# Dense stage in groups of 512 rows, expert weights as pieces of one transfer, five one-hot tables by ScalarE

## The chip, the cores and the metric

The kernel runs on one core of one Trainium2 chip. The metric is the device time of one execution in microseconds (us). TensorE (PE) multiplies, VectorE (DVE) and ScalarE (ACT) work element by element, GpSimd (POOL) does small work and indirect transfers, SyncE (SP) issues transfers. All five run their own instruction streams and meet at semaphores.

## The reference

Three stages follow one another, all in float32.

```python
# 1. decayed linear attention, q, k, v, a: (4, 8, 768, 48)
new_re, new_im = ar * S_re - ai * S_im, ar * S_im + ai * S_re
S_re, S_im = new_re + kv, new_im            # kv = outer(k_t, v_t), for each t
y[:, :, t] = einsum('bhd,bhde->bhe', q_t, S_re)
# 2. expert layer: x (3072, 384), 8 experts of width 1024, one expert a row
e_idx = argmax(x @ w_gate + modality_bias[modality_id])
h = maximum(x[mask] @ w1[e], 0); out[mask] = gate_w * (h @ w2[e])
# 3. dense gated layer: width 1536
g = x @ w_gate2; return (g * sigmoid(g) * (x @ w_val)) @ w_out
```

## The kernel before

The first 270 us are the attention in chunks of 128 positions, and the router. Its rows of x (24 tiles of 128 rows, 384 columns) are scaled by the gate and stored.

**Sorting.** Every row gets a position in the order of its expert. Position = 128 x high part + low part. DVE writes 24 one-hot tables of the low part (`lo_onehot`, line 1287; 128x128, fp16), PE multiplies each with the one-hot of the high part (line 1997), and DVE copies the result as the list of row numbers, `sorted_id` (line 1289). POOL, which also zeroes a buffer just before, gathers the first four tiles of rows by this list (lines 603 and 605), then those of the later groups, and stores them sorted (lines 614 to 624).

**Expert stage, about 290 to 515 us.** Groups of up to 400 rows (`GE` = 384 + 16) belong to one expert each. There are 8 groups in this run, with 8 steps each. A step w takes one weight piece: 384 columns for the first product and 384 for the second. SP loads it by two transfers of 192 KB (lines 788 and 791): the w1 part as three runs of 512 bytes a partition, the w2 part as one run of 1536 bytes. Every matmul works on float32 split in a high and a low part, of which three products are formed: ACT writes the high part of the weights (line 1661), DVE subtracts it for the low part (`expert_low`, line 1308). PE does nine matmuls up (line 2034) and nine down (line 2047), 400 columns each. SP loads piece 4 only when the first gathers have landed, and piece 5 behind the rows of group 1, which wait for the store of the sorted rows. DVE makes the low parts of pieces 0 and 1 as soon as ACT has their high parts, right behind line 1289.

**Dense stage, from about 516 us.** The rows go in 8 groups of 384 (`TG` = 3 tiles). Each group has 12 steps, one for each 128 columns of the inner width. A step w consists of
- `gv(w)`, line 2083: 3 x 3 x 2 = 18 matmuls with the group's rows as the moving operand, into PSUM bank w%2 (gate) and 2 + w%2 (value);
- the sigmoid by ACT (line 1743), then on DVE two multiplications (lines 1366, 1367), the high part (line 1372) and the low part (line 1373);
- `dn(w)`, line 2095: for each of the three tiles three matmuls of 384 columns into bank 4 + tile.

PE's order is gv(w), dn(w - 1), gv(w + 1), dn(w). Behind the last step of a group ACT copies the tiles (line 1750), and POOL scatters them to the output by `sorted_id` (line 639). In steps 5, 7 and 9 DVE splits the next group's rows (lines 1356, 1357), which SP has loaded in transposed form from `yT_scratch`. The first group's rows are loaded as soon as the stores that reach into them have landed (`s_need`), and split behind the last expert step.

One arena, `group_work`, holds the expert stage's buffers; the dense stage reuses its parts, and `xT_parts` and `act_parts` as well, at other widths.

Of the kernel before, what the change touches and what calls it, by code (L numbers as in the profile page):

```python
# [5 lines left out]
def build(nc, q, k, v, a_re, a_im, q_rows, k_rows, v_rows, a_re_rows, a_im_rows, modality_id, moe_w_gate, modality_bias, w1, w2,  # L6
          w_gate, w_val, w_out, out):
    F32 = mybir.dt.float32
# [7 lines left out]
    ds = bass.ds  # L16
# [33 lines left out]
    GE = GW + EXTRA  # L50
    MG = NG + NE - 1
# [12 lines left out]
    ID_AT = VOTE_AT + 8  # L64

# [7 lines left out]
    with ctx:  # L73
# [20 lines left out]
        def carver(region):  # L94
            taken = [0]

            def carve(*dims):
# [8 lines left out]
                if len(dims) == 1:  # L106
# [25 lines left out]
        halves = arena[:, ONEHOT_AT:ONEHOT_AT + NT * (P + 2 * NT) // 2].bitcast(F16)  # L132
# [82 lines left out]

        we_p = ph("expert_parts", [P, SLOTS, 2, PIECE], F32R)
        x_p = ph("xT_parts", [P, 2, 2, KC, GE], F32R)
        act_p = ph("act_parts", [P, 2, 2, GE], F32R)
# [83 lines left out]
        s_hi = sem("position_hi_onehot_ready")  # L302
        s_lo = sem("position_lo_onehot_ready")
        s_ids = sem("sorted_ids_in_psum")
# [72 lines left out]

        def prepared_ahead(w):
            return w + AHEAD < MG * FC and (w // FC != NG - 1 or (w + AHEAD) // FC == NG - 1)

        def down_done(eng, w):
            g, f = divmod(w, FFC)
            if f == FFC - 1:
                eng.wait_ge(s_ot, TG * (g + 1))
            else:
                eng.wait_ge(s_o, w - g + 1)
# [4 lines left out]
        def x_tile(slot, i):  # L391
            return xg[:, slot, i] if i < TG else xg_last[:, slot]

        w1_v = w1.rearrange("e (k p) f -> p e k f", p=P)
        w2_v = w2.rearrange("e (c p) d -> p e c d", p=P)
# [43 lines left out]
        def _(pool):  # L439
# [167 lines left out]
            for t in range(1, NG):  # L607
# [9 lines left out]
                if t == 1:  # L617
                    for i in range(TG):
                        pool.wait_ge(s_xf[i], 16)
                    pool.dma_start(xs_dram[0:GW, :].rearrange("(i p) d -> p i d", p=P), xg[:, 0]).then_inc(s_xs0, 16)  # L620
# [7 lines left out]
            link(nc.gpsimd.tensor_scalar(begin[:, 0:MG], tab[0:1, 1, 0:MG], float(GW), 16.0, ALU.is_lt, ALU.mult))  # L628
# [6 lines left out]
            for g in range(NG):  # L635
                for i in range(TG):
                    t = g * TG + i
# [6 lines left out]
        def _(sp):  # L644
# [137 lines left out]
            def load_weights(w, e):  # L782
                t, f = divmod(w, FC)

                if w >= RAW:
                    sp.wait_ge(s_wl, w - RAW + 1)
                at = w_raw[:, w % RAW]
                sp.dma_start(at[:, 0:KC * P].rearrange("p (k f) -> p k f", k=KC),
                             w1_v[:, ds(e, 1), :, f * P:(f + 1) * P].rearrange("p o k f -> p (o k) f")
                             ).then_inc(s_wr[w % RAW], 16)  # L790
                sp.dma_start(at[:, KC * P:PIECE],
                             w2_v[:, ds(e, 1), f, :].rearrange("p o d -> p (o d)")).then_inc(s_wr[w % RAW], 16)

            def load_rows(t):
# [4 lines left out]
                if t >= 2:  # L799
                    sp.wait_ge(s_xTp, KC * (t - 1))  # L800
                    after(sp, s_xl[t % 2], 32 * ((t - 1) // 2))
                sp.dma_start(xg[:, t % 2], xs_dram[ds(first, GW), :].rearrange("(i p) d -> p i d", p=P)
# [1332 lines left out]
```

## Time and profile before

| | us |
|---|---|
| median of 3 runs | 985.26 (984.2 to 986.14) |
| profiled execution | 984.72 |
| its span | 983.0 |
| PE busy | 922.0 (94%) |
| DVE busy | 560.0 (57%) |
| ACT busy | 376.2 (38%) |
| POOL busy | 185.4 (19%) |

A record of a matmul runs from its start to a modelled end, and the records overlap; the distance between starts is what one costs in a row of them. Idle time of an engine costs only where the engine that ends last waits for it. Times stand from the span's start. The mean granted clock of TensorE was 0.984 of full speed.

### The profile page before, as it was taken

The page shows a single profiled execution, that of the slowest core. Times are in us where ns is not written, and L with a number is a line of the kernel's source. Part 1 is how long each engine was busy: PE and PEld are TensorE (multiplying, and loading weights), DVE is VectorE, ACT ScalarE, POOL GpSimd, SP SyncE. Part 2 cuts the span into 40 slices and gives each one's busy share as a digit, 9 for nine tenths or more (in the row PEclk, how much of TensorE's full clock was granted, in tenths as well). Part 3 has the DMA queues.
Part 4 walks back from the last instruction along what each step waited for, and adds up shares of the span by engine and source line. Part 5 has one row for each costly group of instructions (what it writes and reads, how often), then busy time and mean ns, then how long its engine had stood idle before and what let it go on. Part 6 is the DMA issues. An engine that isn't in the chain of part 4 may idle for free.

```text
span 983.0 us, 15493 instructions
## 1 busy us (share of the span) xinstructions
PE 922.0 (94%) x5986; PEld 880.3 (90%) x5986; DVE 560.0 (57%) x960; ACT 376.2 (38%) x538; POOL 185.4 (19%) x207
## 2 busy tenths in 40 slices
PE   2699999999959999999999999999999999999996
PEld 0577888888849999999999999999999999999995
DVE  6999787755555666666654544444454544445442
ACT  8998897846343444444441111111111111111111
POOL 7236253532753111100000010100101010010101
PEclk9899999999959999999999999999999999999999
DMA  5555432120368987766511010100001010000000
GB/s 176 140 184 162 85 98 67 33 59 3 129 215 279 327 245 239 239 193 190 172 48 51 1 49 1 49 1 25 25 2 47 1 49 1 25 25 1 25 1 24
DMA packets 94262, 90.57 MB, mean 92 GB/s; under 512 B 27599, under 2 KB 89311, under 8 KB 94180
## 3 DMA queue, kind: packets, MB, share of 16 engines
q1 hardware_dynamic: 83044, 62.92, 21.5%
q0 software_dynamic: 4288, 14.18, 4.2%
q10 hardware_dynamic: 6848, 12.39, 3.8%
q8 instruction: 50, 0.82, 0.3%
q14 instruction: 32, 0.26, 0.1%
HBM read 69.72 MB, written 19.72 MB: 91 GB/s over the span
## 4 chain that ended last, share of the span: by engine, by line
PE 86%; ACT 5%; DVE 2%; issue 2%; DMA 2%; POOL 1%; SPq 0%; POOLq 0%; ACTq 0%; DVEq 0%
PE psum L2083 30%; PE psum L2095 15%; PE psum L2034 10%; PE psum L2047 10%; PE psum L1786 4%; PE psum L1795 4%; PE psum L1831 2%; PE psum L1776 2%; PE psum L1812 2%; PE psum L1834 2%; PE psum L1765 1%; PE psum L1767 1%; ACT L1384 1%; PE psum L2004 1%; DMA group_work<-in_w 1%
## 5 line engine op out<-in xcount | busy, mean ns | idle before, releaser
L2083 PE MATMUL psum<-xT_parts,w_parts 128*128 128x384 f32 x1728 | 318.5, 337 | 1.5 <-DVE xT_parts L1357 1.5
L2083 PEld LDWEIGHTS psum<-xT_parts,w_parts 128*128 128x128 f32 x1728 | 303.9, 188 | 1.8 <-issue 1.8
L1366 DVE TENSOR_TENSOR group_work<-group_work,psum 128x384 f32<-128x384 f32 x96 | 53.3, 555 | 234.9 <-ACT group_work L1743 234.9
L1743 ACT ACTIVATE group_work<-psum 128x384 f32<-128x384 f32 x96 | 47.2, 492 | 364.1 <-PE psum L2083 359.6
L2095 PE MATMUL psum<-w_parts,act_parts 128*128 128x384 f32 x864 | 168.0, 338 | 1.6 <-DVE act_parts L1373 1.6
L2095 PEld LDWEIGHTS psum<-w_parts,act_parts 128*128 128x128 f32 x864 | 152.3, 188 | 4.3 <-DVE act_parts L1373 4.3
L639 POOL DMA_INDIRECT out<-group_work,sorted_id x24 | 23.4, 977 | 535.3 <-ACT group_work L1750 530.4
L2034 PE MATMUL psum<-xT_parts,expert_parts 128*128 128x400 f32 x576 | 118.3, 350 | 1.3 <-DVE expert_parts L1308 1.3
L2047 PE MATMUL psum<-act_parts,expert_parts 128*128 128x400 f32 x576 | 114.9, 343 | 0.0
L2034 PEld LDWEIGHTS psum<-xT_parts,expert_parts 128*128 128x128 f32 x576 | 104.9, 190 | 1.6 <-DVE expert_parts L1308 1.4
L2047 PEld LDWEIGHTS psum<-act_parts,expert_parts 128*128 128x128 f32 x576 | 104.9, 188 | 0.2
L1313 DVE SCALAR_TENSOR_TENSOR act_parts<-psum,act_parts 128x400 fp32r<-128x400 f32 x64 | 36.8, 575 | 68.4 <-ACT act_parts L1682 68.3
L1682 ACT ACTIVATE act_parts<-psum 128x400 fp32r<-128x400 f32 x64 | 32.3, 505 | 113.4 <-PE psum L2034 113.4
L1308 DVE TENSOR_TENSOR expert_parts<-group_work,expert_parts 128x768 fp32r<-128x768 f32 x64 | 61.3, 958 | 14.9 <-ACT expert_parts L1661 14.9
L1462 ACT ACTIVATE arena<-psum 128x1024 f32<-128x1024 f32 x48 | 49.1, 1024 | 28.9 <-PE psum L1786 28.7
L1661 ACT ACTIVATE expert_parts<-group_work 128x768 fp32r<-128x768 f32 x64 | 53.7, 838 | 8.8 <-DMA group_work<-in_w 8.8
L1373 DVE TENSOR_TENSOR act_parts<-group_work,act_parts 128x384 fp32r<-128x384 f32 x96 | 53.7, 559 | 3.3
L1367 DVE TENSOR_TENSOR group_work<-group_work,psum 128x384 f32<-128x384 f32 x96 | 53.2, 554 | 3.3
L1786 PE MATMUL psum<-ident,arena 128*128 128x128 f32 x384 | 53.5, 284 | 1.0 <-ACT arena L1462 1.0
L947 DVE TENSOR_TENSOR arena<-psum,causal 128x512 f32<-128x512 f32 x48 | 33.0, 688 | 37.1 <-PE psum L1795 36.8
L1795 PE MATMUL psum<-arena 128*128 128x128 f32 x384 | 53.0, 282 | 1.1 <-ACT arena L1462 1.1
L1786 PEld LDWEIGHTS psum<-ident,arena 128*128 128x128 f32 x384 | 43.1, 144 | 9.9 <-issue 9.3
(201 smaller groups left out, 1055.2 us busy)
## 6 DMA issues: line engine op xcount, KB each, us to landing
group_work<-in_w SPq DMA_DIRECT2D x128, 192.0 KB, 3.4
yT_scratch<-group_work ACTq DMA_DIRECT2D x8, 600.0 KB, 6.0
arena<-in_q_rows SPq DMA_DIRECT2D x24, 192.0 KB, 3.6
arena<-in_k_rows SPq DMA_DIRECT2D x24, 192.0 KB, 3.9
arena<-in_v_rows SPq DMA_DIRECT2D x24, 192.0 KB, 3.7
x_scratch<-x_all SPq DMA_DIRECT2D x24, 192.0 KB, 1.9
group_work<-yT_scratch SPq DMA_DIRECT2D x8, 576.0 KB, 3.8
xs_scratch<-group_work POOLq DMA_DIRECT2D x7, 576.0 KB, 4.9
```

Source lines behind the costliest of these rows:

```text
L1308: nc.vector.tensor_tensor(low, w_raw[:, w % RAW], high.bitcast(F32), ALU.subtract).then_inc(s_wl, 1)
L1366: link(nc.vector.tensor_tensor(sig[:, w % 2, :], sig[:, w % 2, :], psum[:, w % 2, 0:GW], ALU.mult))
L1367: link(nc.vector.tensor_tensor(sig[:, w % 2, :], sig[:, w % 2, :], psum[:, 2 + w % 2, 0:GW], ALU.mult))
L1373: nc.vector.tensor_tensor(low, sig[:, w % 2], high.bitcast(F32), ALU.subtract).then_inc(s_act, 1)
L1462: nc.scalar.activation(qkT[:, u % 3], psum[:, 2:4, :], ACT.Copy).then_inc(c_tev, 1)
L1661: nc.scalar.activation(we_p[:, w % SLOTS, 0], w_raw[:, w % RAW], ACT.Copy).then_inc(s_wh, 1)
L1786: last = nc.tensor.transpose(psum[:, 2 + j, hh * P:(hh + 1) * P], qk_nat[:, n % 3, j, HG * g + hh, :], ident[:])
L1795: last = nc.tensor.matmul(psum[:, 4 + u % 2, at], qkT[:, u % 3, 1, at], qkT[:, u % 3, 0, at], start=True, stop=True)
L2034: last = nc.tensor.matmul(psum[:, w % 2, 0:GE], we_p[:, w % SLOTS, i, k * P:(k + 1) * P], x_p[:, j, x_slot(t), k, :], start=(k == n == 0), ...
L2047: last = nc.tensor.matmul(psum[:, 4 + k, 0:GE], we_p[:, w % SLOTS, i, at:at + P], act_p[:, j, w % 2], start=(f == n == 0), stop=(f == FC - ...
L2083: last = nc.tensor.matmul(psum[:, b, 0:GW], wt[:, i, k, f * P:(f + 1) * P], x_p[:, j, g % 2, k, 0:GW], start=(k == n == 0), stop=(k == KC ...
L2095: last = nc.tensor.matmul(psum[:, 4 + i, 0:DM], act_p[:, a, w % 2, i * P:(i + 1) * P], w_o_p[:, c, f, :], start=(f == n == 0), stop=(f == ...
```

## The change

1. The host lays the expert weights out as pieces: for each expert and each 128 inner columns, 128 partitions with 768 numbers in a row. SP loads a piece by one transfer, and ACT waits for one transfer instead of two.
2. The dense stage has 6 groups of 512 rows (`TD` = 4 tiles, `WD` = 512) instead of 8 of 384. gv has 512 columns, dn four tiles a step in banks 4 to 7. Copies, scatters and the loads of rows follow.
3. The buffers of both stages get places of their own: the rows and parts of even and odd expert groups are separate tensors, as are the dense stage's. The first dense load additionally waits until the rows of group 6 are transposed. Of the conditional groups (none runs here) the rows always use slot 1.
4. The last five one-hot tables (t = 19 to 23) are made by ACT, by two operations each: |low - lane|, then relu(1 - that). The low part of the position is computed two DVE operations earlier, and the tables stand ahead of ACT's table load for the sigmoid.
5. DVE waits, before the low parts of pieces 0 and 1, for the gather of the second tile.

```diff
+    TD = 4
+    ND = NT // TD
+    WD = TD * P
+    LO_ACT = NT - 5
...
+        lo_off = halves[:, NT * (P + 2 * NT):].rearrange("p (i l) -> p i l", i=2)
...
+        w_raw = st_sb("expert_raw", [P, RAW, PIECE])
+        x_p_0 = st_sb("xT_parts_0", [P, 2, KC, GE], F32R)
+        xg_0 = st_sb("x_rows_0", [P, TG, DM])
...
+        xd_0 = ph("dense_xT_parts_0", [P, 2, KC, WD], F32R)
+        yT_in = ph("dense_yT", [P, KC, WD])
...
+        xd_1 = ph("dense_xT_parts_1", [P, 2, KC, WD], F32R)
+        act_d = ph("dense_act_parts", [P, 2, 2, WD], F32R)
...
-                sp.dma_start(at[:, 0:KC * P].rearrange("p (k f) -> p k f", k=KC),
-                             w1_v[:, ds(e, 1), :, f * P:(f + 1) * P].rearrange("p o k f -> p (o k) f")
-                             ).then_inc(s_wr[w % RAW], 16)
-                sp.dma_start(at[:, KC * P:PIECE],
-                             w2_v[:, ds(e, 1), f, :].rearrange("p o d -> p (o d)")).then_inc(s_wr[w % RAW], 16)
+                sp.dma_start(w_raw[:, w % RAW], w_pieces[ds(e, 1), f].rearrange("o p n -> p (o n)")).then_inc(s_wr[w % RAW], 16)
...
             sp.wait_ge(s_yst, needed)
-            sp.dma_start(yT_in, yT_dram[:, 0:GW].rearrange("(k p) n -> p k n", p=P)).then_inc(s_gl0, 16)
+            sp.wait_ge(s_xTp, KC * (NG - 1))
+            sp.dma_start(yT_in[:], yT_dram[:, 0:WD].rearrange("(k p) n -> p k n", p=P)).then_inc(s_gl0, 16)
...
+            nc.vector.scalar_tensor_tensor(pos_lo[:], pos_hi[:], -float(P), pos[:, 0], ALU.mult, ALU.add).then_inc(s_pl, 1)
             link(nc.vector.tensor_tensor(hi_onehot, pos_hi[:].unsqueeze(1).to_broadcast([P, NT, NT]), tile_iota[:],
                                          ALU.is_equal))
...
-            for t in range(NT):
+            dve.wait_ge(s_pl, 1)
+            for t in range(LO_ACT):
                 nc.vector.tensor_scalar(lo_onehot[:, t], lane[:], pos_lo[:, t:t + 1], None, ALU.is_equal).then_inc(s_lo, 1)
...
+            dve.wait_ge(s_xf[1], 16)
             for w in range(AHEAD):
                 expert_low(w)
...
+            act_e.wait_ge(s_pl, 1)
+            for t in range(LO_ACT, NT):
+                slot = lo_off[:, t % 2]
+                after(act_e, s_loa, t - LO_ACT - 1)
+                nc.scalar.activation(slot, lane[:], ACT.Abs, scale=-1.0, bias=pos_lo[:, t:t + 1]).then_inc(s_off, 1)
+                act_e.wait_ge(s_off, t - LO_ACT + 1)
+                nc.scalar.activation(lo_onehot[:, t], slot, ACT.Relu, scale=-1.0, bias=1.0).then_inc(s_loa, 1)
             nc.scalar.preload_act_table_set("sigmoid_and_others")
...
-                            last = nc.tensor.matmul(psum[:, b, 0:GW], wt[:, i, k, f * P:(f + 1) * P],
-                                                    x_p[:, j, g % 2, k, 0:GW], start=(k == n == 0),
+                            last = nc.tensor.matmul(psum[:, b, :], wt[:, i, k, f * P:(f + 1) * P],
+                                                    xd[g % 2][:, j, k], start=(k == n == 0),
...
-                for i in range(TG):
+                for i in range(TD):
                     if f == 0 and g > 0:
-                        pe.wait_ge(s_ob, (g - 1) * TG + i + 1)
+                        pe.wait_ge(s_ob, (g - 1) * TD + i + 1)
```

## Rows read from the trace of the kernel before

**Rows 1.** Page part 4, the chain that ended last: shares of the span by engine.

```profile
PE 86%; ACT 5%; DVE 2%; issue 2%; DMA 2%; POOL 1%; SPq 0%; POOLq 0%; ACTq 0%; DVEq 0%
```

**Rows 2.** Page part 5, costliest groups: count, then busy us, mean ns, idle before.

```profile
L2083 PE MATMUL psum<-xT_parts,w_parts 128*128 128x384 f32 x1728 | 318.5, 337 | 1.5 <-DVE xT_parts L1357 1.5
...
L1366 DVE TENSOR_TENSOR group_work<-group_work,psum 128x384 f32<-128x384 f32 x96 | 53.3, 555 | 234.9 <-ACT group_work L1743 234.9
...
L1373 DVE TENSOR_TENSOR act_parts<-group_work,act_parts 128x384 fp32r<-128x384 f32 x96 | 53.7, 559 | 3.3
...
L947 DVE TENSOR_TENSOR arena<-psum,causal 128x512 f32<-128x512 f32 x48 | 33.0, 688 | 37.1 <-PE psum L1795 36.8
```

**Rows 3.** Windows, 528 to 576 us: busy of each engine, granted clock, DMA share, GB/s.

```profile
528.00:576.00 48.00, 48.00 (x275) 48.00 (x274) 22.76 (x46) 4.92 (x10) 0.00 (x0) 1.00 0.05 13
```

**Rows 4.** Timeline, dense stage, end of group 0: start us, us, instructions, [idle before].

```profile
567.50 3.34 PE L2083 MATMUL psum<-xT_parts,w_parts 128*128 128x384 f32 x18
570.67 1.74 PE L2095 MATMUL psum<-w_parts,act_parts 128*128 128x384 f32 x9
...
572.25 3.30 PE L2083 MATMUL psum<-xT_parts,w_parts 128*128 128x384 f32 x18
575.39 1.74 PE L2095 MATMUL psum<-w_parts,act_parts 128*128 128x384 f32 x9
...
577.55 0.48 ACT L1743 ACTIVATE group_work<-psum 128x384 f32<-128x384 f32 x1
...
580.30 1.85 PE L2095 MATMUL psum<-w_parts,act_parts 128*128 128x384 f32 x9
```

**Rows 5.** Timeline of PE, expert stage, 340 to 354 us.

```profile
340.73 1.80 PE L2034 MATMUL psum<-xT_parts,expert_parts 128*128 128x400 f32 x9
...
353.83 1.79 PE L2034 MATMUL psum<-xT_parts,expert_parts 128*128 128x400 f32 x9
```

**Rows 6.** Timeline, start of the dense stage.

```profile
516.05 6.60 PE L2083 MATMUL psum<-xT_parts,w_parts 128*128 128x384 f32 x36 [1.46 <-DVE xT_parts L1357]
520.38 0.49 ACT L1743 ACTIVATE group_work<-psum 128x384 f32<-128x384 f32 x1 [4.58 <-DMA yT_scratch<-group_work]
...
523.09 1.85 PE L2095 MATMUL psum<-w_parts,act_parts 128*128 128x384 f32 x9 [0.45 <-DVE act_parts L1373]
```

**Rows 7.** Groups of ACT with shapes kept apart: busy us, mean ns, idle before.

```profile
L1467 ACT ACTIVATE arena<-psum 128x512 f32<-128x512 f32 x24 | 14.3, 596 | 8.9 <-PE psum L1834 7.3 <-PE psum L1831 1.0
...
L1478 ACT ACTIVATE rt<-rt 128x128 f32<-128x128 f32 x1 | 0.3, 309 | 0.0
```

**Rows 8.** Groups of DVE with shapes kept apart.

```profile
L1372 DVE CAST act_parts<-group_work 128x384 fp32r<-128x384 f32 x96 | 34.6, 360 | 3.3
```

**Rows 9.** Timeline, end of the kernel: first and last of three scatters.

```profile
974.42 0.97 POOL L639 DMA_INDIRECT out<-group_work,sorted_id  x1 [51.66 <-ACT group_work L1750]
...
976.97 0.96 POOL L639 DMA_INDIRECT out<-group_work,sorted_id  x1 [0.30 <-issue]
```

**Rows 10.** Timeline, 276 to 309 us: tables, gathers, first weights, fifth weight piece.

```profile
276.17 4.34 DVE L1287 TENSOR_SCALAR arena<-lane,pos_lo 128x128 f16<-128x128 f16 x24
...
279.70 1.08 PE L1997 MATMUL psum<-arena 128*128 128x24 f16 x8 [0.34 <-DVE arena L1287]
...
281.06 0.96 DVE L1308 TENSOR_TENSOR expert_parts<-group_work,expert_parts 128x768 fp32r<-128x768 f32 x1
281.91 1.23 POOL L603 DMA_INDIRECT group_work<-x_scratch,sorted_id  x1 [2.32 <-DVE sorted_id L1289]
283.44 1.53 POOL L603 DMA_INDIRECT group_work<-x_scratch,sorted_id  x1 [0.30 <-issue]
...
286.53 0.87 POOL L603 DMA_INDIRECT group_work<-x_scratch,sorted_id  x1 [0.30 <-issue]
...
308.37 1.91 PE L2034 MATMUL psum<-xT_parts,expert_parts 128*128 128x400 f32 x9 [1.30 <-DVE expert_parts L1308]
```

**Rows 11.** Chain of waits in order of time: the transfer before 306.5 us.

```profile
301.09 5.37 DMA group_work<-in_w
```

More of the change, by code:

```diff
@@ L633, in _ @@
             nc.gpsimd.tensor_copy(tab[0:1, 3, 0:1], begin[:, 0:1]).then_inc(s_need, 1)
-            for g in range(NG):
-                for i in range(TG):
-                    t = g * TG + i
+            for g in range(ND):
+                for i in range(TD):
+                    t = g * TD + i
                     pool.wait_ge(s_ob, t + 1)
@@ L849, in _ @@
             sp.sem_inc(s_yall, 1)
-            for g in range(1, NG):
+            for g in range(1, ND):
                 load_group_yT(g)
             for i in range(2):
-                sp.wait_ge(s_out[i], 16 * TG * (NG // 2))
+                sp.wait_ge(s_out[i], 16 * TD * (ND // 2))
         @block.vector
@@ L1360, in _ @@
             more_groups(dve, total, NG, NG, group)
-            for g in range(NG):
+            for g in range(ND):
                 for f in range(FFC):
@@ L1734, in _ @@
             more_groups(act_e, total, NG, NG, group)
-            for g in range(NG):
+            for g in range(ND):
                 for f in range(FFC):
@@ L2001, in transpose_rows @@
                 at = psum[:, x_bank(t, k), i * P:min((i + 1) * P, GE)]
-                rows = x_tile(t % 2, i)[:, k * P:(k + 1) * P]
+                rows = x_tile(x_slot(t), i)[:, k * P:(k + 1) * P]
                 if i < TG:
@@ L2090, in dn @@
                 pe.wait_ge(s_act, w + 1)
-                for i in range(TG):
+                for i in range(TD):
                     if f == 0 and g > 0:
-                        pe.wait_ge(s_ob, (g - 1) * TG + i + 1)
+                        pe.wait_ge(s_ob, (g - 1) * TD + i + 1)
                     for n, (a, c) in enumerate(PRODUCTS):
-                        last = nc.tensor.matmul(psum[:, 4 + i, 0:DM], act_p[:, a, w % 2, i * P:(i + 1) * P],
+                        last = nc.tensor.matmul(psum[:, 4 + i, 0:DM], act_d[:, a, w % 2, i * P:(i + 1) * P],
                                                 w_o_p[:, c, f, :], start=(f == n == 0),
@@ L2099, in dn @@
                         last.then_inc(s_ot, 1)
-                    elif i == TG - 1:
+                    elif i == TD - 1:
                         last.then_inc(s_o, 1)
             pe.wait_ge(s_ws, DP)
-            for w in range(NG * FFC + 1):
+            for w in range(ND * FFC + 1):
                 g, f = divmod(w, FFC)
-                if w < NG * FFC:
+                if w < ND * FFC:
                     gv(w)
```

115 lines of the change are left out of this document (66 added, 49 removed).

## The prediction

> **What bounds the kernel now.** I read the chain of waits first: TensorE (PE) holds 86% of it [rows 1], so an edit elsewhere counts only where PE waits for it. Then the costliest groups: the largest single group is the gate and value products of the dense stage, 1728 matmuls of 384 columns [rows 2]. The windows say how tight that stage is: between 528 and 576 us PE is busy for all 48 us, at a granted clock of 1.00 (2.4 GHz), while VectorE (DVE) works 22.76 us and ScalarE (ACT) 4.92 us [rows 3]. So only the number and size of the matmuls, and the places where their row breaks, can change it. The reader is to see two such places in the timeline, behind each group of twelve steps and at the stage's first down products [rows 4, 6], and a third one before the stage, at 308.37 [rows 10].
>
> **The price of a matmul.** The record of one (337 ns) is its latency; the price is the distance of starts. In group 0, 18 gate and value matmuls take 570.67 - 567.50 = 3.17 us, or 176.1 ns each; in group 1, 575.39 - 572.25 = 3.14, or 174.4; nine down matmuls take 1.58, or 175.6 [rows 4]. 384 columns at 2.4 GHz are 160 ns, so 14.4 to 16.1 ns are left, mean 15.3. Is this a share or a fixed part? The expert stage has 400 columns: from 340.73 to 353.83 lie four steps of 18, so 13.10/72 = 181.9 ns; less 166.7 that leaves 15.2 [rows 5]. Sixteen more columns cost 6.6 ns, what the clock alone gives. I take it as fixed: 213.3 + 15.3 = 228.6 ns for 512 columns. No row has 512 columns on PE. The bounds are 213.3 (bare columns) and 175.3 x 512/384 = 233.7 (all in proportion); I take 228.6 because the only two sizes that show the slope agree with it.
>
> The Trainium skill (TensorE: Matmul & The Clock Gate, Back-to-back issue gap) gives N/2.4 + 2.5 ns for an isolated gap of a warm array. The trace has some 13 ns more at both sizes, so it does not agree here. By that rule 512 columns would be 215.8 ns, which is close to the rival "bare columns" below.
>
> **Dense stage, groups of 512 rows.** Steps fall from 8 x 12 = 96 to 6 x 12 = 72, gate and value matmuls from 1728 to 1296. Down matmuls stay 864 (12 a step, still 384 columns). I count from the first gate matmul (516.05) to the end of the last gate and value step.
> - Gate and value: 1728 x 175.3 = 302.9 us becomes 1296 x 228.6 = 296.3: -6.6.
> - Down products in that stretch: 94 x 9 = 846 become 70 x 12 = 840, the rest lies in the tail: 6 x 0.176 = -1.0.
> - Group ends: at 576.97 ends the last down product of group 0 (575.39 + 1.58); its last tile is copied by ACT, then comes the sigmoid (577.55), four DVE operations, and the next down product at 580.30, 0.19 after the gate step is through (576.97 + 3.14); its nine then take 1.85 instead of 1.74 [rows 4]. So 0.30 each, seven times: 2.1. After: sigmoid from 480 [rows 4] to 596 ns [rows 7], two products from PSUM from 555 to 688 each [rows 2], the cast from 360 to 360 x 512/384 = 480 at most [rows 8], the subtraction from 559 to about 690 (as the PSUM one). The chain grows from 3.33 to about 3.33 + 0.12 + 0.27 + 0.12 + 0.13 = 3.97 us, the gate step that covers it from 3.14 to 18 x 0.2286 = 4.11. No stall is left, with 0.14 to spare; if it were short by as much again, it would cost under 0.2 x 5 = 1.0. -2.1.
> - Stage start: two gate steps are through at 516.05 + 6.34 = 522.39, the down product begins at 523.09, because the sigmoid began only at 520.38 [rows 6]. What holds ACT there is behind its store of the last expert group and does not grow. After, the sigmoid can run at 520.4, the chain ends at 520.4 + 0.6 + 2.6 + 0.1 = 523.7, two gate steps end at 516.05 + 8.23 = 524.28. -0.7. The three first splits grow by 0.25 each, yet the first is ready long before 516.05, where PE starts after its own branch.
> - In a step of 4.11 + 2.11 = 6.22 us DVE has about 2.6 us, with a split 3.8; ACT 0.6. Neither becomes late.
> - Tail: after the last gate step PE waits for the chain, +0.57 by the sizes above. Then the output tiles go one by one: copies by ACT keep pace with PE (0.49 to 0.53), POOL takes (976.97 - 974.42)/2 = 1.27 us for each scatter [rows 9], and there are four instead of three behind the last products: +1.27. Together +1.8.
> - The new wait of SP for the transposes of group 6 stands before the first load of the dense input; they are through more than 50 us earlier. The first load may now need two stores instead of one; both are over 100 us old.
> Sum: -6.6 - 1.0 - 2.1 - 0.7 + 1.8 = -8.6 us. With 213.3 or 233.7 ns a matmul it would be -28.4 or -2.0.
>
> **Five one-hot tables by ACT.** DVE makes 24 tables from 276.17 in 4.34 us (0.18 each); PE is behind it, and from 279.70 needs 1.08 us for its last eight products, about 0.13 each [rows 10]. Nineteen tables end some 0.9 us earlier, but then PE must still do the last products at its own rate, so at least 5 x 0.13 remain: gain 0.2 (0 to 0.9). ACT makes its five with two operations each; nearest row 309 ns for 128x128 [rows 7]: 5 x 2 x 0.33 = 3.3 us from about 275.6 (where ACT has scaled the last rows), done at 278.9, while PE asks after 279.6. Its table load of 1.3 us moves behind them to 280.2, where the first weight piece lands anyway. If ACT were late, that piece has 8 us of cover before the first expert matmul. The position remainder moved ahead of two DVE operations only swaps places.
>
> **First weight splits behind the second tile.** POOL issues four gathers. Undisturbed one takes 0.87 to 0.95 with 0.30 between; the first begins only at 281.91, as DVE's subtraction (281.06 + 0.96) ends, and takes 1.23; the second, under the second subtraction, 1.53 [rows 10]. That is 0.6 + 0.3 + 0.6 = 1.5 us. Once the subtractions wait for the second tile (about 285.2) they meet the fourth gather and the first of the next group instead, whose chain (gather, store, row load) gates weight piece 5. So 1.5 is the most for the gathers ahead and 0.5 the likely part for that chain; a loss of 0.5 is the lower end.
>
> The Trainium skill (SBUF — State Buffer, Who interferes with whom) says that a tensor_tensor with two SBUF inputs blocks only GpSimd's reads, and infers that descriptor generation needs writes. By that rule the subtractions would not disturb the gathers, and this edit would be worth 0. The row of 1.53 us speaks against the rule; one row only.
>
> **Pieces of one transfer.** 128 weight loads become 64 of 3072 bytes a partition. At steady state nobody waits for them. The exception is the chain at 301.09: a piece lands 5.37 us after its second issue, and PE, idle 1.30 us, begins at 308.37 [rows 10, 11]. One issue less is 0.6 us, fewer and longer packets perhaps 0.5 more, but the queue is full there, so I count 0.6 together with what follows from the earlier chain. The step at 308.37 moves by 0.2 + 0.5 + 0.6 = 1.3 us in all (bounds: +0.5 to -3.3, all of the 1.5 + 0.9 and most of the idle 1.30, less overlap).
>
> **Sum.** -8.6 - 1.3 = -9.9. The profiled execution took 984.72 (span 983.0), which gives 974.8; the median shown is 0.54 higher, which gives 975.4. I predict 975.2.
>
> **Rivals.**
> 1. The extra per matmul is a share of its columns: 233.7 ns. For: only two near sizes show the slope. Against: both leave 15.2 to 15.3. Gate and value products then save nothing; -9.9 + 6.6 = -3.3, 981.9. Chance 0.12.
> 2. The fixed part hides behind longer streams: 213.3 ns. Against: 400 columns hide none of it. -9.9 - 19.8, about 955. Chance 0.03.
> 3. Slower: a product that fills its whole bank pays the fixed part twice when the next one accumulates into the same bank: 228.6 + 15.3 = 243.9 ns, 1296 x 15.3 = +19.8, about 995. It decides from 228.6 + 9900/1296 = 236.2 ns on. For: no matmul here fills a bank. Against: ACT and DVE handle 512 columns at the plain slope. Chance 0.05.
> 4. The early edits do nothing or harm (up to +0.5): the dense part alone gives 976.6 to 977. It is inside the likeliest case.
> The likeliest case has 0.80 and its own range, from 1.5 ns a matmul either way (1.9 us) and the early bounds, is 971.5 to 978.5. The range that holds 8 in 10 takes in part of rival 1: 970.5 to 981.0. A measurement here tells about 0.2% (2 us) from no change. Faster by more: 0.80 + 0.03 + most of rival 1, some 0.90; within 0.2%: 0.05; slower: 0.05.
>
> **What would show it.** Right: 18 gate matmuls in 4.11 us by their starts, no idle time of PE at the five group ends, six such groups, four scatters at the end, PE's last gate step over near 960 less the early gain. The first gather at about 281 with 0.95 us, 19 tables on DVE, the step of 308.37 near 307. Wrong: 4.21 us a step (rival 1), 3.84 (rival 2), 4.25 or more (rival 3), or the down products waiting in each group's first step.

## The result and the profile after

The changed kernel takes 981.22 us (median of 17 runs, 979.08 to 984.34) against 985.10 (17 runs) before: ratio 0.9965, 95% interval 0.9953 to 0.9976, that is 3.9 us. Forecast were 975.2 us and a range of 970.5 to 981.0. It is faster, but by 39% of what was forecast. The profiled execution took 980.17 us, span 978.4, against 984.72 and 983.0.

The costliest groups of the changed kernel, page part 5 (count, busy us, mean ns, idle before), against [rows 2]:

```profile
L2120 PE MATMUL psum<-dense_xT_parts,w_parts 128*128 128x512 f32 x1296 | 313.3, 395 | 1.7 <-DVE dense_xT_parts L1384 1.7
L1393 DVE TENSOR_TENSOR dense_act<-dense_act,psum 128x512 f32<-128x512 f32 x72 | 49.5, 688 | 250.4 <-ACT dense_act L1777 250.4
L1777 ACT ACTIVATE dense_act<-psum 128x512 f32<-128x512 f32 x72 | 43.2, 600 | 366.8 <-PE psum L2120 366.8
L2132 PE MATMUL psum<-w_parts,dense_act_parts 128*128 128x384 f32 x864 | 163.9, 338 | 1.2 <-DVE dense_act_parts L1400 1.2
```

A quarter fewer gate and value matmuls, yet their busy time went only from 318.5 to 313.3 us. Below, the timeline of two steps of the dense stage, and of the end of its first group, against [rows 4]:

```profile
524.34 4.36 PE L2120 MATMUL psum<-dense_xT_parts,w_parts 128*128 128x512 f32 x18
528.54 2.27 PE L2132 MATMUL psum<-w_parts,dense_act_parts 128*128 128x384 f32 x12
...
530.65 4.34 PE L2120 MATMUL psum<-dense_xT_parts,w_parts 128*128 128x512 f32 x18
534.84 2.27 PE L2132 MATMUL psum<-w_parts,dense_act_parts 128*128 128x384 f32 x12
...
593.69 4.34 PE L2120 MATMUL psum<-dense_xT_parts,w_parts 128*128 128x512 f32 x18
...
597.87 2.27 PE L2132 MATMUL psum<-w_parts,dense_act_parts 128*128 128x384 f32 x12
```

18 matmuls of 512 columns take 528.54 - 524.34 = 4.20 us and 534.84 - 530.65 = 4.19, so 233.1 ns each (over all steps behind the first two the mean is 4.190 us, 232.8 ns). The twelve down matmuls take 2.11 us, 175.8 each, as before. At the group end the next down products begin at 597.87 = 593.69 + 4.18: no stall.

Start and end of the stage, same view, against [rows 6, 9]:

```profile
513.78 8.61 PE L2120 MATMUL psum<-dense_xT_parts,w_parts 128*128 128x512 f32 x36 [1.74 <-DVE dense_xT_parts L1384]
518.25 0.60 ACT L1777 ACTIVATE dense_act<-psum 128x512 f32<-128x512 f32 x1 [5.00 <-PE psum L2120]
...
522.23 2.27 PE L2132 MATMUL psum<-w_parts,dense_act_parts 128*128 128x384 f32 x12
...
966.93 2.39 PE L2132 MATMUL psum<-w_parts,dense_act_parts 128*128 128x384 f32 x12 [1.20 <-DVE dense_act_parts L1400]
...
968.60 0.97 POOL L664 DMA_INDIRECT out<-dense_out,sorted_id  x1 [67.62 <-ACT dense_out L1784]
...
972.42 0.97 POOL L664 DMA_INDIRECT out<-dense_out,sorted_id  x1 [0.30 <-issue]
```

The way to the first expert step, against [rows 10]:

```profile
274.50 3.67 DVE L1313 TENSOR_SCALAR arena<-lane,pos_lo 128x128 f16<-128x128 f16 x19
...
278.70 0.18 DVE L1315 TENSOR_SCALAR sorted_id<-psum 128x24 uint32<-128x24 f32 x1 [0.53 <-PE psum L2034]
...
279.81 1.24 POOL L628 DMA_INDIRECT x_rows<-x_scratch,sorted_id  x1 [1.73 <-DVE sorted_id L1315]
281.34 0.96 POOL L628 DMA_INDIRECT x_rows<-x_scratch,sorted_id  x1 [0.30 <-issue]
...
284.54 1.83 DVE L1334 TENSOR_TENSOR expert_parts<-expert_raw,expert_parts 128x768 fp32r<-128x768 f32 x2 [5.66 <-DMA x_rows<-x_scratch,sorted_id]
285.03 1.33 POOL L630 DMA_INDIRECT x_last_rows<-x_scratch,sorted_id  x1 [0.31 <-issue]
...
305.68 1.90 PE L2071 MATMUL psum<-xT_parts,expert_parts 128*128 128x400 f32 x9 [0.86 <-DVE expert_parts L1334]
```

POOL's first gather still begins 0.93 us after the list and still takes 1.24, though DVE does nothing then.

To add the stages up I count each profile from one DVE instruction, the one that writes `pos_hi`, which all kernels here have. "Step 5" is the first matmul of weight piece 5, "last gate" the start of the down products behind the last gate step.

| us | before | changed | again | third | e2 | e3 | e4 | e6 | e7 | e8 | e9 |
|---|---|---|---|---|---|---|---|---|---|---|---|
| `pos_hi` at | 274.88 | 273.33 | 274.91 | 276.64 | 273.33 | 272.87 | 274.96 | 273.30 | 273.39 | 273.07 | 274.74 |
| list, from there | 5.93 | 5.37 | 5.38 | 5.37 | 5.38 | 5.37 | 5.26 | 5.82 | 5.81 | 5.38 | 5.37 |
| first expert step | 15.43 | 14.36 | 14.34 | 14.41 | 14.31 | 14.82 | 14.73 | 15.58 | 14.76 | 14.32 | 14.35 |
| clock back at 2.4 GHz | 18.41 | 18.09 | 19.43 | 18.43 | 17.72 | 19.07 | 18.61 | 21.52 | 18.67 | 19.16 | 18.28 |
| low part of piece 5 ready | 33.44 | 32.30 | 31.60 | 31.63 | 31.07 | 32.63 | 33.44 | 33.43 | 31.45 | 28.88 | 31.25 |
| step 5 | 33.49 | 32.35 | 31.98 | 31.68 | 31.19 | 32.68 | 33.50 | 33.61 | 31.87 | 31.85 | 31.43 |
| PE idle before step 5 | 1.30 | 0.86 | none | none | none | 0.49 | 1.53 | none | none | none | none |
| step 5 to dense stage | 207.68 | 208.10 | 208.14 | 207.87 | 207.80 | 207.89 | 208.01 | 208.20 | 208.31 | 208.28 | 207.90 |
| dense stage to last gate | 453.82 | 449.67 | 449.64 | 449.65 | 455.31 | 449.70 | 449.67 | 449.69 | 451.16 | 451.24 | 449.81 |
| last gate to end | 13.13 | 14.95 | 14.93 | 14.97 | 13.17 | 14.96 | 14.96 | 14.99 | 14.98 | 14.96 | 13.52 |

"Clock back" is where the granted clock, which fell to 0.50 some 2 us ahead of `pos_hi`, returns to 1.00. "None" is under 0.15 us.

The three profiles of the changed kernel (first, "again", "third") reach `pos_hi` at 273.33, 274.91 and 276.64, in code that the change does not touch. So the 1.55 us by which its first profile is ahead there is chance. The rest of that pair of profiles: -1.1 up to step 5, +0.4 up to the dense stage, -4.15 in it, +1.8 behind it, together -3.0. Counted the same way, "again" comes to -3.4 and "third" to -3.9. Step 5 begins when PE is through with the steps before it and the low part of piece 5 is there, and the rows on the idle time say which of the two came last: the piece before the change, in e3, in e4 and in the first profile of the changed kernel; PE's own pace in the others (in "third" the two coincide). That pace hangs on the clock: in e6, for one, it stays at 1.2 GHz for 5.9 us behind the first expert step, in the kernel before for 3.0.

### The profile page after: what moved, and what is told of

Same layout as the page of the kernel before. It is cut to its first block, busy times and chain, and to the rows that moved or that the text cites. A ratio compares the mean times of both kernels' runs of the same rounds, so it can differ in the third digit from the quotient of the medians.

```text
span 978.4 us, 14262 instructions
## 1 busy us (share of the span) xinstructions
PE 916.6 (94%) x5554; PEld 820.2 (84%) x5554; DVE 542.8 (55%) x847; ACT 375.2 (38%) x524; POOL 185.7 (19%) x207
## 4 chain that ended last, share of the span: by engine, by line
PE 85%; ACT 6%; issue 3%; DVE 2%; DMA 2%; POOL 1%; SPq 0%; POOLq 0%; ACTq 0%; DVEq 0%
PE psum L2120 31%; PE psum L2132 15%; PE psum L2071 10%; PE psum L2084 10%; PE psum L1820 4%; PE psum L1829 4%; PE psum L1865 2%; PE psum L1810 2%; PE psum L1846 2%; PE psum L1868 2%; PE psum L1799 2%; PE psum L1801 1%; ACT L1411 1%; ACT arena L1489 1%; PE psum L2041 1%
## 5 line engine op out<-in xcount | busy, mean ns | idle before, releaser
L2120 PE MATMUL psum<-dense_xT_parts,w_parts 128*128 128x512 f32 x1296 | 313.3, 395 | 1.7 <-DVE dense_xT_parts L1384 1.7
L2120 PEld LDWEIGHTS psum<-dense_xT_parts,w_parts 128*128 128x128 f32 x1296 | 242.8, 188 | 53.7 <-issue 2.0
L1393 DVE TENSOR_TENSOR dense_act<-dense_act,psum 128x512 f32<-128x512 f32 x72 | 49.5, 688 | 250.4 <-ACT dense_act L1777 250.4
L1777 ACT ACTIVATE dense_act<-psum 128x512 f32<-128x512 f32 x72 | 43.2, 600 | 366.8 <-PE psum L2120 366.8
L2132 PE MATMUL psum<-w_parts,dense_act_parts 128*128 128x384 f32 x864 | 163.9, 338 | 1.2 <-DVE dense_act_parts L1400 1.2
L2132 PEld LDWEIGHTS psum<-w_parts,dense_act_parts 128*128 128x128 f32 x864 | 153.5, 188 | 8.0 <-DVE dense_act_parts L1400 1.5
L664 POOL DMA_INDIRECT out<-dense_out,sorted_id x24 | 25.2, 1051 | 531.7 <-ACT dense_out L1784 527.7
L2071 PE MATMUL psum<-xT_parts,expert_parts 128*128 128x400 f32 x576 | 118.6, 351 | 0.9 <-DVE expert_parts L1334 0.9
L1334 DVE TENSOR_TENSOR expert_parts<-expert_raw,expert_parts 128x768 fp32r<-128x768 f32 x64 | 61.3, 959 | 19.0 <-ACT expert_parts L1688 13.4
L1688 ACT ACTIVATE expert_parts<-expert_raw 128x768 fp32r<-128x768 f32 x64 | 53.7, 839 | 4.2 <-DMA expert_raw<-in_w_pieces 4.1
L1400 DVE TENSOR_TENSOR dense_act_parts<-dense_act,dense_act_parts 128x512 fp32r<-128x512 f32 x72 | 49.9, 693 | 2.5
L1394 DVE TENSOR_TENSOR dense_act<-dense_act,psum 128x512 f32<-128x512 f32 x72 | 49.4, 686 | 2.5
```

The costliest lines, as they stand in the source:

```text
L1334: nc.vector.tensor_tensor(low, w_raw[:, w % RAW], high.bitcast(F32), ALU.subtract).then_inc(s_wl, 1)
L1393: link(nc.vector.tensor_tensor(sig[:, w % 2, :], sig[:, w % 2, :], psum[:, w % 2, :], ALU.mult))
L1394: link(nc.vector.tensor_tensor(sig[:, w % 2, :], sig[:, w % 2, :], psum[:, 2 + w % 2, :], ALU.mult))
L1400: nc.vector.tensor_tensor(low, sig[:, w % 2], high.bitcast(F32), ALU.subtract).then_inc(s_act, 1)
L1688: nc.scalar.activation(we_p[:, w % SLOTS, 0], w_raw[:, w % RAW], ACT.Copy).then_inc(s_wh, 1)
L2071: last = nc.tensor.matmul(psum[:, w % 2, 0:GE], we_p[:, w % SLOTS, i, k * P:(k + 1) * P], x_p[x_slot(t)][:, j, k], start=(k == n == 0), st ...
```

## The experiments

Each median stands beside one of the kernel before, taken on the same chip at the same time; e1 to e4 are one such series, e5 to e8 a second, e9 to e11 a third. Medians of different series are compared by their ratios to the kernel before. The ratios are those of the record and need not be the quotient of the medians. e1 and e10 were run once each, for their traces. A "-" line in a diff is of the changed kernel, unless another is named.

**e1: what a column costs.** Nine runs of 64 matmuls ahead of the dense stage; `w_b` and `x_b` are bfloat16 copies of the same numbers.

```diff
+            for n in (512, 384, 256, 128, 448):
+                for r in range(64):
+                    nc.tensor.matmul(psum[:, 7, 0:n], w_p[:, 0, r % 2 * P:(r % 2 + 1) * P], xd[0][:, 0, 0, 0:n],
+                                     start=r == 0, stop=r == 63)
+            for r in range(64):
+                nc.tensor.matmul(psum[:, 2 + r % 2, :], w_p[:, 0, r % 2 * P:(r % 2 + 1) * P], xd[0][:, 0, 0], start=True, stop=True)
+            for n in (512, 384, 256):
+                for r in range(64):
+                    nc.tensor.matmul(psum[:, 7, 0:n], w_b[:, r % 2 * P:(r % 2 + 1) * P], x_b[:, 0:n],
+                                     start=r == 0, stop=r == 63)
```

> The changed kernel with nine runs of 64 extra matmuls ahead of the dense stage, DVE and ACT idle: float32 (split form) of 512, 384, 256, 128 and 448 columns into one bank, 512 alternating between two banks, then 512, 384 and 256 columns of bfloat16. Theory A (after the result): a column costs 0.4516 ns and a matmul 1.9 ns besides, at any width, so 512 gives 233, 448 gives 204, 384 gives 175, 256 gives 117.5. Rival B, the prediction's: 15.3 ns fixed, and a surcharge of 4.5 ns only where the bank is full: 512 gives 233 in one bank, 448 gives 202.0, 384 gives 175, 256 gives 122.0; if the surcharge is for coming back to the same bank, the alternating banks give 228.6. Whose surcharge is it: if that of the array, bfloat16 gives 233 and 175 as well; if that of float32 operands, bfloat16 comes near the bare columns, 216 and 162. If it is the work of DVE and ACT beside PE, all of them come near the bare columns here. The extra matmuls lengthen the kernel by some 105 us.

Groups of PE in that stretch with shapes kept apart, and then its timeline (start, length):

```profile
L2151 PE MATMUL psum<-dense_xT_parts,w_parts 128*128 128x512 f32 x64 | 15.1, 396 | 1.7 <-DVE gap L1392 1.7
L2154 PE MATMUL psum<-dense_xT_parts,w_parts 128*128 128x512 f32 x64 | 15.1, 395 | 0.0
L2157 PE MATMUL psum<-gap 128*128 128x512 bf16 x64 | 14.0, 379 | 0.0
L2151 PE MATMUL psum<-dense_xT_parts,w_parts 128*128 128x448 f32 x64 | 13.3, 367 | 0.0
L2151 PE MATMUL psum<-dense_xT_parts,w_parts 128*128 128x384 f32 x64 | 11.4, 338 | 0.0
L2157 PE MATMUL psum<-gap 128*128 128x384 bf16 x64 | 10.6, 326 | 0.0
L2151 PE MATMUL psum<-dense_xT_parts,w_parts 128*128 128x256 f32 x64 | 7.7, 281 | 0.0
L2151 PE MATMUL psum<-dense_xT_parts,w_parts 128*128 128x128 f32 x64 | 7.3, 274 | 0.0
```

```profile
514.72 54.17 PE L2151 MATMUL psum<-dense_xT_parts,w_parts 128*128 128x512 f32 x320 [1.75 <-DVE gap L1392]
568.72 15.10 PE L2154 MATMUL psum<-dense_xT_parts,w_parts 128*128 128x512 f32 x64
583.66 31.38 PE L2157 MATMUL psum<-gap 128*128 128x512 bf16 x192
614.80 8.62 PE L2126 MATMUL psum<-dense_xT_parts,w_parts 128*128 128x512 f32 x36
```

The busy time of a group is 64 distances of starts and some 0.16 us by which the last record sticks out: 512 columns 233.4 ns, 448 205.3, 384 175.6, 256 117.8; 128 columns take 111.6, more than their share, which stays unexplained here. From 256 to 512 a column costs 115.6/256 = 0.452 ns, and 2.2 ns are fixed. Busy times are rounded to 0.1 us, so each of these is good to 0.8 ns. The starts of the five blocks in the same trace (514.72, 529.67, 540.93, 548.52, 555.62, the next at 568.72) give 233.6, 175.9, 118.6, 110.9 and 204.7, that is 0.449 ns a column and 3.6 fixed. So the law is 0.45 ns a column and 2 to 4 ns a matmul. Alternating banks give (583.66 - 568.72)/64 = 233.4 as well. bfloat16 takes (614.80 - 583.66)/64 = 486.6 ns for 1152 columns in three matmuls; 480.0 are the bare columns at 2.4 GHz, so 2.2 ns a matmul. Theory A holds (448 columns gave 205 where the rival had 202.0, 256 gave 118 where it had 122.0). The surcharge of 8% on a column is one of these float32 operands, not of the array, the bank, or the work of DVE and ACT. The N/2.4 + 2.5 ns of the Trainium skill (TensorE: Matmul & The Clock Gate, Back-to-back issue gap) agrees for bfloat16, not for these operands.

**e10: whose four bytes.** The weights kept the same, a stride, changing rows.

```diff
+            for n in (256, 512):
+                for r in range(64):
+                    nc.tensor.matmul(psum[:, 7, 0:n], w_p[:, 0, 0:P], xd[0][:, 0, 0, 0:n], start=r == 0, stop=r == 63)
+            for r in range(64):
+                nc.tensor.matmul(psum[:, 7, 0:256], w_b[:, r % 2 * P:(r % 2 + 1) * P],
+                                 x_b.rearrange("p (n t) -> p n t", t=2)[:, :, 0], start=r == 0, stop=r == 63)
...
+            for r in range(64):
+                nc.tensor.matmul(psum[:, 7, 0:384], w_p[:, 0, r % 2 * P:(r % 2 + 1) * P], xd[0][:, r % 2, r % 3, 0:384],
+                                 start=r == 0, stop=r == 63)
```

> The changed kernel with extra matmuls ahead of the dense stage, 64 of each: float32 (split form) of 256 and of 512 columns with one and the same weights, bfloat16 of 256 columns read with a stride of two elements, bfloat16 of 256 contiguous, bfloat16 of 512 with the same weights, float32 of 384 columns whose rows change between high and low part and three blocks. Theory: the 8% on a column belong to reading four bytes a column: float32 117.6 and 233.4 whatever the weights do, bfloat16 contiguous 109.9 and 216, and with the stride, four bytes apart, either 109.9 (the bytes taken count) or 117.6 (the distance counts). Rival: the surcharge comes from changing the weights of four bytes under way; then float32 with the same weights comes to 109 and 216.

```profile
L2151 PE MATMUL psum<-dense_xT_parts,w_parts 128*128 128x512 f32 x64 | 15.0, 395 | 0.0
L2153 PE MATMUL psum<-gap 128*128 128x256 bf16 x64 | 7.4, 274 | 0.0
L2156 PE MATMUL psum<-gap 128*128 128x256 bf16 x64 | 7.1, 272 | 0.0
```

The same weights over and over: (15.0 - 0.16)/64 = 231.9 ns for 512 columns of float32 (232.5 by the starts). So the surcharge is not one of changing weights. It is not shown that the moving rows alone carry it: the trace has a weight load before each of the 64 matmuls even so, 188 ns long in float32 and 98 ns in bfloat16, and no run pairs rows of one type with weights of the other. bfloat16 with the stride takes (7.4 - 0.16)/64 = 113.1 ns, contiguous 108.4 (113 to 114 and 109 from start to start): the rows alone can cost time, and whether bytes or distance count is not settled, since the stride lies between the two ends.

The last block, whose rows jump between places, has a mean of 11.46/64 = 179.1 ns for 384 columns (starts 566.55 and 578.01), but that is one distance of 366 ns at its start. The others run 173, 175, 175, 181, 176 over and over, mean 176, as in e1: changing rows costs nothing.

The block of 256 float32 columns began while the clock was down. Windows of it and of a stretch behind it (us, busy PE and PEld, granted clock, DMA share, GB/s):

```profile
515.20:518.40 3.20, 3.20 (x17) 3.20 (x16) 0.50 0.48 173
518.60:521.60 3.00, 3.00 (x28) 3.00 (x27) 1.00 0.49 123
```

In the first, the starts lie 213 to 214 ns apart. 256 columns at 1.2 GHz are 213.3 ns, so at the half clock nothing of the surcharge is seen, while at 2.4 GHz the same matmuls take 118. So the 8% show here at the full clock alone. Why is not shown.

**e2: dense groups of 384 in the changed kernel.**

```diff
-    TD = 4
+    TD = 3
```

> The changed kernel with dense groups of 384 rows (TD = 3), all else kept. Theory: the groups of 512 are worth -4.3 us up to the last gate step and +2.0 at the tail, so this kernel is 2.3 us slower than the changed one: 983.5, and 1.6 under the kernel before. The prediction's view (fixed cost saved, 8.6 us) would give 989.8. If the groups gave nothing, 981.2. Trace: gate steps of 3.14 to 3.17 us, a stall of 0.3 at each of seven group ends.

983.34 us against 983.88 of before, ratio 0.9998 (0.9983 to 1.0013). The 1.6 us under the kernel before that were expected are at the edge of this interval; the 989.8 us of the prediction's view are far outside it. In the trace the dense stage takes 455.31 us instead of 453.82. The timeline has it:

```profile
563.79 3.33 PE L2120 MATMUL psum<-dense_xT_parts,w_parts 128*128 128x384 f32 x18
566.95 1.74 PE L2132 MATMUL psum<-w_parts,dense_act_parts 128*128 128x384 f32 x9
568.53 3.33 PE L2120 MATMUL psum<-dense_xT_parts,w_parts 128*128 128x384 f32 x18
571.70 1.75 PE L2132 MATMUL psum<-w_parts,dense_act_parts 128*128 128x384 f32 x9
573.29 3.32 PE L2120 MATMUL psum<-dense_xT_parts,w_parts 128*128 128x384 f32 x18
576.62 1.85 PE L2132 MATMUL psum<-w_parts,dense_act_parts 128*128 128x384 f32 x9
578.31 3.33 PE L2120 MATMUL psum<-dense_xT_parts,w_parts 128*128 128x384 f32 x18
581.48 1.75 PE L2132 MATMUL psum<-w_parts,dense_act_parts 128*128 128x384 f32 x9
```

In group 0 a gate step takes 3.16 to 3.17, and it does so in the odd groups too (578.31 to 581.48), where the kernel before had 3.14 [rows 4]. The places of the buffers are what differs between the two in this stage, so the 1.5 us are put down to them; no run changes the places alone.

**e6: the dense groups alone.** Of the changed kernel the tables, the wait and the single transfer are taken back (their diffs are those of e7, e3 and e4).

> The kernel before with the dense groups of 512 rows alone: weights by two transfers, 24 tables on DVE, no wait for the second tile's gather (the new places of the buffers stay). Theory: -2.3 us against the kernel before, 982.8; from the router's end to the fifth weight step as long as before (33.5 us). The prediction's view: -8.6, 976.5. Rival: the new places of the buffers by themselves cost or give something, then it lies off 2.3 by over 1.

981.62 us against 984.36, ratio 0.9977 (0.9962 to 0.9992), that is -0.8 to -3.7 us, with the theory's -2.3 inside and the prediction's -8.6 far outside. By the table the stages from `pos_hi` on sum to -1.6.

**e3: without the wait for the second tile.**

```diff
-            dve.wait_ge(s_xf[1], 16)
```

> The changed kernel without DVE's wait for the second tile's gather. Theory: the subtractions lengthen only the second gather (0.96 to 1.53 us), the start of the first (0.93 after the list is there, 1.24 long) stays: the step at 305.68 comes 0.3 to 0.6 later relative to the router's end, total +0.4 (0 to 0.7). The prediction's view: first gather from 0.3 to 0.9 after the list and 1.5 us in all for the gathers. By the Trainium skill (SBUF — State Buffer, Who interferes with whom) a subtraction with two SBUF inputs does not hold up descriptor generation: the second gather would take 0.95 here too, total 0.

979.79 us (5 runs) against 983.88, ratio 0.9961 (0.9947 to 0.9974): not slower than the 0.9960 that the changed kernel has in the other two series, though an interval of this width could hide the 0.4 us that were expected. Timeline of DVE and POOL:

```profile
279.06 1.89 DVE L1334 TENSOR_TENSOR expert_parts<-expert_raw,expert_parts 128x768 fp32r<-128x768 f32 x2 [0.63 <-ACT expert_parts L1687]
279.34 1.79 POOL L628 DMA_INDIRECT x_rows<-x_scratch,sorted_id  x1 [1.72 <-DVE sorted_id L1315]
281.42 0.96 POOL L628 DMA_INDIRECT x_rows<-x_scratch,sorted_id  x1 [0.30 <-issue]
```

The first gather takes 1.79 instead of 1.24 us under the subtractions, the first expert step comes 0.46 later; step 5, 32.68 after `pos_hi`, lies 0.3 to 1.0 behind the three profiles of the changed kernel. So the contention is real in both kernels (1.53 in [rows 10], 1.33 at 285.03 above), and it is worth about half a microsecond at the first expert step. The inference of the Trainium skill (SBUF — State Buffer, Who interferes with whom) that such a subtraction leaves descriptor generation alone does not fit these three rows.

**e4: two transfers again.**

```diff
-                sp.dma_start(w_raw[:, w % RAW], w_pieces[ds(e, 1), f].rearrange("o p n -> p (o n)")).then_inc(s_wr[w % RAW], 16)
+                sp.dma_start(at[:, 0:KC * P].rearrange("p (k f) -> p k f", k=KC),
+                             w1_v[:, ds(e, 1), :, f * P:(f + 1) * P].rearrange("p o k f -> p (o k) f")
+                             ).then_inc(s_wr[w % RAW], 16)
+                sp.dma_start(at[:, KC * P:PIECE],
+                             w2_v[:, ds(e, 1), f, :].rearrange("p o d -> p (o d)")).then_inc(s_wr[w % RAW], 16)
```

> The changed kernel with the expert weights again in their own layout, by two transfers a piece. Theory: only the piece behind the rows of group 1 is waited for; PE's idle before that step grows from 0.86 to 1.3 or 1.8 us, total +0.4 to +1.0. Rival: the full queue at 300 to 310 us sets its landing anyway, +0. A second rival: the 512-byte packets slow the gathers of rows next to them, so the first expert step comes later as well, up to +1.5.

982.71 us, ratio 0.9976 (0.9962 to 0.9990), 2.9 above the median of e3 beside it; against the changed kernel's 0.9965 the ratio says +1.1, and the intervals overlap. Timeline of PE:

```profile
308.46 1.91 PE L2080 MATMUL psum<-xT_parts,expert_parts 128*128 128x400 f32 x9 [1.53 <-DVE expert_parts L1343]
```

Step 5 lies 33.50 after `pos_hi`, as far as before (33.49), though the first expert step is 0.7 earlier: the piece's landing decides there. Its low part is ready at 33.43 to 33.44 in the three profiles with two transfers (before, e4, e6), and at 31.1 to 32.3 in the profiles with one that keep the wait and the order of loads. In e6 PE did not wait for it, because PE itself was through only then; its clock had stayed at 1.2 GHz until 21.52.

**e7: all tables on DVE.**

```diff
-    LO_ACT = NT - 5
+    LO_ACT = NT
```

> The changed kernel with all 24 tables on DVE. Theory: the list of rows comes 0.5 us later from the router's end (5.9 instead of 5.4 us), the first expert step 0.5 later; but the piece behind the rows of group 1 gates 18 us further on, and takes part of it: +0.2 to +0.5 in all. Rival: nothing, because the landing of that piece does not depend on the list; then its step has the same distance of 32.3 us from the router's end. The prediction's figure is 0.2.

981.67 us, ratio 0.9979 (0.9968 to 0.9990), against 980.88 and 0.9960 (0.9948 to 0.9972) of the changed kernel beside it. The list comes 5.81 after `pos_hi` instead of 5.37, so the five tables are worth 0.44. Step 5 lies at 31.87, inside the 31.68 to 32.35 of the changed kernel, so at that point the tables are worth nothing, which was the rival. Its profiled execution lost 1.5 us by something else, see e8; whether its other runs did is not on record.

**e5, e11: the changed kernel again.** No edit.

> The changed kernel itself, once more, as the yardstick for the other three of this call. Theory: 981.2, ratio to the kernel before 0.996; its profile shows how much the landing of weight piece 5 and the front (the attention, untouched) move from one execution to the next. If the front moves by over 1 us between executions of one kernel, the 1.55 us by which it was shorter in the first profile is chance and not an effect of the change.

> The changed kernel as the yardstick beside the split last step: 981.0, ratio to the kernel before 0.996.

980.88 us, ratio 0.9960, and 982.04, ratio 0.9960 (0.9945 to 0.9975).

**e8: weight piece 5 ahead of the rows.**

```diff
+                        load_weights(w, e)
                         sp.wait_ge(s_xs0, 32)
                         sp.wait_ge(s_zero, 16)
                         load_rows(1)
+                        continue
```

> The changed kernel with weight piece 5 loaded right behind piece 4, ahead of the rows of group 1. Theory: the piece no longer waits for the chain of gathers, store and row load, PE's idle of 0.5 to 1.3 us before that step goes, and the rows land before the transposes ask (they have 3 us): -0.9, 980.3. Rival: its 384 KB now run beside the gathers of the next rows and delay the store and the row load, so the transposes of group 1 wait instead; then PE idles at the first transposes, and the total is the same or up to 1 us worse.

981.96 us, ratio 0.9971 (0.9960 to 0.9982): no gain. The piece is now ready at 28.88 instead of 31.6 to 32.3, but step 5 begins at 31.85, by PE's own pace. "Again" and "third" had no idle time there either, so in two of three profiles there was nothing left to win. Windows of PE's pause before the dense stage and of its first two gate steps (us, busy by engine, granted clock, DMA share, GB/s), first of e8, then of the changed kernel:

```profile
511.50:513.20 1.70, 0.00 (x1) 0.03 (x1) 0.82 (x2) 1.00 (x1) 0.00 (x0) 1.00 0.02 5
513.20:523.20 10.00, 10.00 (x36) 7.98 (x37) 2.49 (x4) 0.60 (x1) 0.00 (x0) 0.83 0.44 144
```

```profile
512.00:513.78 1.78, 0.04 (x1) 0.03 (x1) 1.06 (x3) 1.17 (x1) 0.00 (x0) 1.00 0.01 5
513.78:522.23 8.45, 8.45 (x37) 6.87 (x37) 2.49 (x4) 0.60 (x1) 0.00 (x0) 1.00 0.51 167
```

PE stood still for 1.90 us; then the granted clock averages 0.83 over ten microseconds, and two gate steps take 10.01 us instead of 8.45. The same happened in the profile of e7 (1.96 idle, 9.99) and in e10 (1.95 idle, 0.57 over the next 3.4 us), and in none of the others with groups of 512 (idle 1.49 to 1.85). It costs 1.5 to 1.6 us where it strikes. Whether the edit of e8 makes it likelier, one profile cannot say; that stays open.

**e9: the last step in two halves.** Since little but columns costs, the last step can be cut at almost no price.

```diff
+        def parts_of(w):
+            return (slice(0, WD // 2), slice(WD // 2, WD)) if w == ND * FFC - 1 else (slice(0, WD),)
...
-                for b, wt in ((w % 2, w_g_p), (2 + w % 2, w_v_p)):
+                for h, at in enumerate(parts_of(w)):
+                    if h:
+                        pe.wait_ge(s_act, w)
+                    for b, wt in (((w + h) % 2, w_g_p), (2 + (w + h) % 2, w_v_p)):
```

> The changed kernel with its last dense step alone in two halves of 256 columns (gate and value products, sigmoid, DVE's four operations and the wait of the down products each by half). If a column costs 0.45 ns and a matmul hardly anything besides, 36 matmuls of 256 columns take 36 x 117.6 = 4.23 us, as much as 18 of 512 (4.20), and the first half's chain starts 2.1 us earlier: PE's idle 1.20 us before the last down products goes, the first scatter comes 1.7 us earlier after the last gate product, so does the end: -1.7 us against the changed kernel, 979.3. The prediction's view (15.3 ns a matmul) would have the last step cost 18 x 15.3 = 0.28 us more. Rival: the end hangs on the four scatters and what follows, which start no earlier because ACT's copies wait; then 981.0.

979.61 us, ratio 0.9950 (0.9935 to 0.9965); the changed kernel beside it 982.04. Timeline of its end:

```profile
959.57 4.48 PE L2127 MATMUL psum<-dense_xT_parts,w_parts 128*128 128x256 f32 x36
...
963.88 4.38 PE L2140 MATMUL psum<-w_parts,dense_act_parts 128*128 128x384 f32 x24
...
967.55 0.97 POOL L667 DMA_INDIRECT out<-dense_out,sorted_id  x1 [66.27 <-ACT dense_out L1788]
...
971.37 0.97 POOL L667 DMA_INDIRECT out<-dense_out,sorted_id  x1 [0.31 <-issue]
```

The cut step takes 4.31 us (119.7 ns a matmul, expected 117.6), the down products follow without idle time, and the first scatter comes 3.67 us behind the last gate product instead of 5.15. The end follows: 13.52 instead of 14.95. With +0.11 for the step that is -1.3 by the trace, a bit less than the 1.7 expected; the medians say -2.4, the ratios (0.9950 against 0.9960) -1.0, and their intervals overlap. It has the lowest ratio here, but the gain is shown by the trace alone.

## Why the prediction was wrong, point by point

- **The step that failed is the price of a matmul.** "I take it as fixed: 213.3 + 15.3 = 228.6 ns." It is 233.1 in the dense stage (232.8 by the mean of all steps): 0.45 ns a column and only 2 to 4 ns fixed (e1). The extra is almost all a share of the columns. Rival 1 said so, with 233.7, and had a chance of 0.12; its sign, 4.21 us a step, came as 4.19. The term "gate and value, -6.6" is in truth 1728 x 175.3 - 1296 x 233.1 = -0.8 (-1.2 with 232.8). The two widths at hand, 384 and 400, could not tell: by the law of e1 they are 175.8 and 183.0, by a fixed part 175.3 and 182.0, and measured were 175.3 and 181.9. The 1% by which places of buffers differ (174.4 against 176.1 in [rows 4]) is larger than that. The 6.6 ns for 16 columns were taken as proof of a slope, though they lie between 5.8 and 7.5 already by the choice of the buffer.
- **Down products** -1.0 and **group ends and stage start** -2.8: -4.15 in the trace less 0.8 and 1.0 leaves -2.4. Right in kind: e2 has the stall again (573.29 + 3.16 = 576.45, the down products at 576.62 and 1.85 long), the changed kernel none. (6 x 0.176 is 1.1, not 1.0.)
- **Tail** +1.8: 13.13 to 14.95. Right.
- **Tables**: 0.2 forecast, 0.44 and 0.1 for the order measured at the list, nothing that shows at step 5 (e7). The bound "PE must still do the last products" was too strict.
- **First weight splits**: the 0.6 us before the first gather and the 0.3 in it were put down to DVE. Both stay with DVE idle (0.93 and 1.24 in the changed kernel). Only the second gather's 0.6 was DVE's. The 0.5 us forecast at step 5 is 0.3 to 1.0 by e3's trace; its time is too coarse to tell.
- **One transfer**: 0.6 forecast. The piece is ready 1.1 to 2.4 earlier than with two transfers, but of the idle time it removes at most what stood there, 1.30 before and 1.53 in e4. The sum of the early edits, 1.3 at step 5, came out as 1.1, 1.5 and 1.8 in the three profiles. That is in part luck: e4, with the tables and the wait but two transfers, stands at step 5 where the kernel before does, so the split 0.2 + 0.5 + 0.6 was wrong, and part of the spread is the time at which the clock returns. The total does not show it, since e2 is 0.5 under before: 1.5 us are lost in it in the dense stage.
- **Not forecast**: +0.4 between step 5 and the dense stage in the first profile. PE's pause at the branch is 0.3 of it (1.46 before, 1.49 to 1.96 in the profiles with 512); the rest, 0.1, stands in all profiles of the new places, e2 too.
- Sum by the first trace: -0.8 - 1.0 - 2.4 + 1.8 - 1.1 + 0.4 = -3.1, and -3.4 and -3.9 by the other two; the medians say -3.9, their interval is 2.4 to 4.6.

## What to carry to other kernels

A cost law read from two widths 4% apart is no law; before a wider matmul is credited with saved overhead, time three widths, far apart, with the operands and places of the kernel. Where columns alone cost, wide groups save only hand-overs, and they pay at the end, where the last group's chain and scatters stand alone; cut the last step instead. And read every stage of a profile from a common instruction on, since the untouched front moved by up to 3.3 us between executions.

## What the runs showed of the hardware that I had not expected

- Matmuls of split float32 cost 0.45 ns a column, of bfloat16 0.417, both at a granted clock of 1.00, with 2 to 4 ns a matmul fixed (e1). At a granted clock of 0.50 the float32 matmuls of 256 columns took 213 to 214 ns, the bare columns at 1.2 GHz (e10): the surcharge is seen only at the full clock.
- A pause of PE of 1.90, 1.95 and 1.96 us (e8, e10, e7) was followed by 3.4 us at 1.2 GHz, at a cost of 1.56 us in e8; the pauses of 1.49 to 1.85 us at the same place in the other profiles were not.
- POOL's first gather takes 1.24 us and begins 0.93 us after its release, with no other engine in its way; those behind it take 0.95 and follow in 0.30.
